# Feed-forward blocks in expert-sorted token order, with the first block's gather and norm among the last expert slots

### What is the reference?

```python
x = attention(q, k, v)                    # 4 x 8 heads x 576 x 64, masks of stride 32, -> (2304, 512)
# mixture of 8 experts, one per token
e_idx = argmax(x @ w_gate); gate_w = softmax(x @ w_gate)[e_idx]; eom = sigmoid(x @ w_output_gate)
for e in range(8):
    mask = e_idx == e
    y[mask] = gate_w[mask] * eom[mask, e] * (relu(x[mask] @ w1[e]) @ w2[e])   # 512 -> 1024 -> 512
# gated feed-forward part
n = y / sqrt(mean(y * y, -1) + 1e-6) * rms_g
g = n @ w_gate2; out = (g * sigmoid(g) * (n @ w_val)) @ w_out                 # 512 -> 1536 -> 512
```

### What does the change do?

The feed-forward part takes the tokens in the order in which the experts have them, packed without the padding of the slots. `y_rows` holds the slot row of each sorted position. A list in DRAM (`sorted_list`) holds, per sorted position, a token's scale and number: VectorE works out each token's sorted position in a chain of small operations ahead of the second expert's weights, GpSimd scatters the pairs with 18 indirect DMAs of 128 pairs of 8 bytes, two in each of the slots 2 to 10, and ScalarE loads the list back at slot 13. Sorted tile i lies in the first i + 8 slots, so a gather waits for these alone: the first block's three tiles are gathered during the slots 14 to 16, and their norm factors and norm are computed by the slots that follow. TensorE transposes the first block ahead of the last slot's second product, whose low part VectorE now takes straight from PSUM in place of GpSimd. The output rows go out by an indirect DMA, by token number, issued by GpSimd, in place of SyncE's plain stores. Index copies (`y_ids`) fall away, since every gather is written out.

```diff
+FIRST_GATHERS = [14, 15, 16]
...
-        FIRST_BANK = [7, 4, 0]
+        FIRST_BANK = [2, 3, 1]
...
-                if n == EARLY + 2:
-                    for t in range(MTT):
-                        sp.wait_ge(y_loaded[t], 16)
                 chunk(2 + n % 2, src.rearrange("(c p) n -> p c n", p=P), before=E * EC + (n - 3 if n < 2 else n - 1))
-            with sp.Fori(0, NM) as mm:
-                for t in range(MTT):
-                    row = pinned(out[bass.ds(mm * MT + t * P, P), :])
-                    sp.wait_ge(o_copied, mm * MTT + t + 1)
-                    sp.dma_start(row, o_buf[t][:, :]).then_inc(o_stored[t], 16)
...
+            def list_tokens(t):
+                pool.indirect_dma_start(out=LIST, out_offset=bass.IndirectOffsetOnAxis(list_at[:, t:t + 1], 0),
+                                        in_=pairs[:, t, :], in_offset=None).then_inc(list_stored, 16)
+            def gather_tile(i):
+                t = i % MTT
+                slots = min(i + E, SLOTS)
+                pool.wait_ge(y_stored, 16 * slots)
+                if i >= MTT:
+                    pool.wait_ge(n_tr_ready, i - MTT + 1)
+                pool.indirect_dma_start(out=y_in[:, t, :], out_offset=None, in_=YS[0:slots * P, :],
+                                        in_offset=bass.IndirectOffsetOnAxis(y_rows[:, i:i + 1], 0))\
                     .then_inc(y_loaded[t], 16)
+            def scatter_out(i):
+                t = i % MTT
+                pool.wait_ge(o_copied, i + 1)
+                pool.indirect_dma_start(out=out, out_offset=bass.IndirectOffsetOnAxis(listed[:, i, 1:2].bitcast(U32), 0),
+                                        in_=o_buf[t][:, :], in_offset=None).then_inc(o_stored[t], 16)
+            for s in range(SLOTS):
+                slot_step(s, s % 2, gather=s + 3 < SLOTS, x=s + 1 < SLOTS, pick=s + 4 < SLOTS, low=s + 1 < SLOTS)
+                if s == 2:
+                    pool.wait_ge(pairs_ready, 1)
+                if 2 <= s < 2 + NT // 2:
+                    for t in range((s - 2) * 2, (s - 1) * 2):
+                        list_tokens(t)
+                if s in FIRST_GATHERS:
+                    gather_tile(FIRST_GATHERS.index(s))
+                if s == FIRST_GATHERS[-1] + 1:
+                    pool.wait_ge(list_loaded, 16)
+                    pool.tensor_tensor(scale_sq[:, :], listed[:, :, 0], listed[:, :, 0], ALU.mult)\
+                        .then_inc(scale_sq_ready, 1)
...
+                    pool.tensor_tensor(rms[:, :].unsqueeze(2), y_in[:, :, D:D + 1], scale_sq[:, 0:MTT].unsqueeze(2),
+                                       ALU.mult).then_inc(first_mean_ready, 1)
+            for mm in range(1, NM + MTT):
+                for t in range(MTT):
+                    if mm >= MTT:
+                        scatter_out((mm - MTT) * MTT + t)
+                    if mm < NM:
+                        gather_tile(mm * MTT + t)
...
+                if s == 13:
+                    act.wait_ge(list_stored, 16 * NT)
+                    act.dma_start(listed[:, :, :], LIST.rearrange("(p t) w -> p t w", t=NT)).then_inc(list_loaded, 16)
+                if s == FIRST_GATHERS[-1] + 2:
+                    act.wait_ge(first_mean_ready, 1)
+                    act.activation(rms[:, :], rms[:, :], ACT.Sqrt, bias=eps[:, 0:1], scale=1.0 / D)\
+                       .then_inc(root_ready, 1)
...
             for t in range(MTT):
-                if t + 1 < MTT:
-                    norm_root(t + 1, slice(t + 1, t + 2))
                 copy_nT(0, 1, t)
+            store_y(SLOTS - 1)
             pass_steps(0, next_ring=0)
...
+            def last_h_low_part(half):
+                rows = slice(half * 4, half * 4 + 4)
+                dve.wait_ge(h_copied, 2 * (SLOTS - 1) + half + 1)
+                dve.tensor_tensor(h_t[:, 1, rows, :], ps[:, 4 + half, :].rearrange("p (c t) -> p c t", c=4),
+                                  h_t[:, 0, rows, :].bitcast(FP32), ALU.subtract).then_inc(h_last_low, 1)
+            dve.wait_ge(gates_in, 48)
+            norm_factor(0)
+            for t in range(MTT):
+                norm(0, t)
+            end = nc.vector.value_load(tab_end[0:1, E - 2:E - 1], min_val=1, max_val=SLOTS + 1)
+            dve.wait_ge(slots_done, end)
             for n in range(EARLY):
                 split_block(n)
+            for half in range(2):
+                last_h_low_part(half)
+            for t in range(MTT):
+                n_low_part(0, 1, t)
             dve.wait_ge(slots_done, SLOTS + 1)
             split_block(EARLY)
-            for t in range(MTT):
-                norm_factor(t, 0, t, 1)
-                norm(0, t)
-                if t > 0:
-                    n_low_part(0, 1, t - 1)
-            n_low_part(0, 1, MTT - 1)
...
-            down(SLOTS - 1, e, off)
+            last_down = lambda: down(SLOTS - 1, e, off)
...
-            pe.wait_ge(y_copied, SLOTS)
             for t in range(MTT):
                 transpose_n(0, t)
+            last_down()
             gate_val(0, 0, 1)
+            pe.wait_ge(y_copied, SLOTS)
             pass_steps(0, 1, next_ring=0)
```

More of the change, by code:

```diff
@@ L137, in build @@
         scale_sq = c("scale_sq", [P, NT])
-        dest = c("dest", [P, NT + 1], U32)
+        pos_no = c("pos_no", [P, NT])
+        y_rows = c("y_rows", [P, NT], U32)
+        list_at = c("list_at", [P, NT], U32)
+        pairs = c("pairs", [P, NT, 2])
+        listed = c("listed", [P, NT, 2])
         tab_e = c("tab_e", [1, SLOTS], I32)
@@ L143, in build @@
         warm = c("warm", [P, 1])
-        y_ids = c("y_ids", [P, MTT], U32)
+        r_hot16 = c("r_hot16", [P, NT, E], BF16)
+        r_dest = c("r_dest", [P, NT])
+        r_incl = c("r_incl", [P, E, NT])
+        r_tiles = c("r_tiles", [P, E])
+        r_start = c("r_start", [P, E])
+        m_count = c("m_count", [P, E])
+        m_end = c("m_end", [P, E])
+        m_pad = c("m_pad", [P, E])
+        m_back = c("m_back", [P, E])
+        m_each = c("m_each", [P, NT, E])
+        m_past = c("m_past", [P, NT, E - 1])
+        m_sum = c("m_sum", [P, NT])
+        m_at = c("m_at", [P, NT], U32)
+        m_lo_i = c("m_lo_i", [P, NT], U32)
+        m_hi_i = c("m_hi_i", [P, NT], U32)
+        m_lo = c("m_lo", [P, NT])
+        m_hi = c("m_hi", [P, NT])
         rms = c("rms", [P, MTT])
@@ L173, in build @@
         r_best = w("r_best", [P, NT])
-        r_hot16 = w("r_hot16", [P, NT, E], BF16)
         r_g = w("r_g", [P, NT, E])
@@ L179, in build @@
         r_eom = w("r_eom", [P, NT])
-        r_incl = w("r_incl", [P, E, NT])
         r_from = w("r_from", [P, E, NT])
         r_more = w("r_more", [P, E, NT])
-        r_tiles = w("r_tiles", [P, E])
         r_end = w("r_end", [P, E])
-        r_start = w("r_start", [P, E])
         r_pos = w("r_pos", [P, E, NT])
-        r_dest = w("r_dest", [P, NT])
+        dest = w("dest", [P, NT], U32)
         restart = w("restart", [P, E, NT])
@@ L215, in build @@
         n_t = z("n_t", [P, 2 * n_t_size], FP32R)
-        y_in = z("y_in", [P, MTT, D + 1])
-        spare = z("spare", [P, 2, D])
         act_u = z("act_u", [P, 2, MT])
@@ L222, in build @@
         o_buf = [o("o_buf0", [P, D]), o("o_buf1", [P, D]), z("o_buf2", [P, D])]
+        z.at = m.at
+        y_in = z("y_in", [P, MTT, D + 1])
         X = nc.dram_tensor("x_rows", (N, D), FP32).ap()
         YS = nc.dram_tensor("y_slots", (SLOTS * P, D + 1), FP32).ap()
+        LIST = nc.dram_tensor("sorted_list", (N, 2), FP32).ap()
         ps = nc.alloc_psum_tensor("ps", [P, 8, 512], FP32)
@@ L306, in build @@
         y_loaded = [sem(f"y_loaded{i}") for i in range(MTT)]
-        y_picked = sem("y_picked")
+        ids_set = sem("ids_set")
+        pairs_ready = sem("pairs_ready")
+        list_stored = sem("list_stored")
+        list_loaded = sem("list_loaded")
+        scale_sq_ready = sem("scale_sq_ready")
+        h_last_low = sem("h_last_low")
+        first_mean_ready = sem("first_mean_ready")
         mean_ready = sem("mean_ready")
@@ L468, in _ @@
                     src = (v_gate if name == "gate" else v_val)[:, g * 512:(g + 1) * 512]
-                if n == EARLY + 2:
-                    for t in range(MTT):
-                        sp.wait_ge(y_loaded[t], 16)
                 chunk(2 + n % 2, src.rearrange("(c p) n -> p c n", p=P), before=E * EC + (n - 3 if n < 2 else n - 1))
-            with sp.Fori(0, NM) as mm:
-                for t in range(MTT):
-                    row = pinned(out[bass.ds(mm * MT + t * P, P), :])
-                    sp.wait_ge(o_copied, mm * MTT + t + 1)
-                    sp.dma_start(row, o_buf[t][:, :]).then_inc(o_stored[t], 16)
-            for t in range(MTT):
-                sp.wait_ge(o_stored[t], 16 * NM)
         @block.gpsimd
@@ L522, in _ @@
                       allow_small_or_imprecise_dtypes=True).then_inc(cst, 1)
+            pool.iota(pos_no[:, :], [[P, NT]], base=0, channel_multiplier=1,
+                      allow_small_or_imprecise_dtypes=True).then_inc(cst, 1)
```

(123 more changed lines are left out.)

### What did one profiled run look like?

How to read it: one execution, slowest core, us unless ns; L and a number is a source line. 1 busy time by engine, 2 the same in 40 slices (tenths; PEclk the granted TensorE clock), 3 DMA queues, 4 the chain that set the end, 5 groups by cost and what they waited for, 6 DMA issues and landing times.

```text
span 968.7 us, 17081 instructions
## 1 busy us (share of the span) xinstructions
PE 923.4 (95%) x5584; PEld 808.3 (83%) x5585; DVE 448.2 (46%) x757; ACT 329.8 (34%) x771; POOL 244.3 (25%) x298
## 2 busy tenths in 40 slices
PE   9999983999999999999849999999999999999998
PEld 6888862788888888888639999999999999999997
DVE  5888878715616566281037333333333333233222
ACT  5666660444444444444322122112112122211111
POOL 2333342535546566463220000000000000000000
PEclk9999995999999999999969999999999999999999
DMA  7777862815335366162031000000001001000000
GB/s 166 180 179 179 252 241 80 318 53 217 120 134 211 130 217 205 55 209 84 22 119 44 12 23 33 12 22 32 6 16 43 0 22 43 0 0 11 23 1 33
DMA packets 94404, 90.72 MB, mean 94 GB/s; under 512 B 65088, under 2 KB 65536, under 8 KB 94368
## 3 DMA queue, kind: packets, MB, share of 16 engines
q1 hardware_dynamic: 84640, 67.68, 22.8%
q0 software_dynamic: 6128, 16.01, 5.3%
q10 hardware_dynamic: 3600, 6.57, 1.8%
HBM read 74.23 MB, written 16.00 MB: 93 GB/s over the span
## 4 chain that ended last, share of the span: by engine, by line
PE 94%; DVE 2%; ACT 1%; DMA 1%; issue 1%; POOL 0%; ACTq 0%; DVEq 0%; POOLq 0%
PE ps L1524 31%; PE ps L1542 15%; PE ps L1447 15%; PE ps L1431 15%; PE ps L1295 3%; PE ps L1273 3%; PE ps L1283 2%; PE ps L1459 2%; PE ps L1249 2%; PE ps L1407 1%; PE ps L1263 1%; PE ps L1501 1%; PE ps L1339 1%; PE ps L1351 1%; PE ps L1237 1%
## 5 line engine op out<-in xcount | busy, mean ns | idle before, releaser
L1524 PE MATMUL ps<-n_t,arena 128*128 (+1 forms) x1728 | 315.4, 337 | 1.4 <-DVE n_t L1168 1.4
L1524 PEld LDWEIGHTS ps<-n_t,arena 128*128 128x128 f32 x1728 | 305.7, 189 | 8.2 <-DVE n_t L1168 1.8
L1542 PE MATMUL ps<-arena,u_split 128*128 128x512 f32 x648 | 164.0, 397 | 0.9 <-DVE u_split L1181 0.9
L1447 PE MATMUL ps<-arena,h_t 128*128 x600 | 146.8, 399 | 3.7 <-POOL h_t L585 3.7
L1431 PE MATMUL ps<-arena,x_t 128*128 x600 | 146.9, 402 | 3.5 <-issue 1.8
L998 DVE CAST arena<-stage 128x2048 fp32r<-128x2048 f32 x39 | 66.5, 1705 | 171.9 <-PE ps L1447 167.7
L1542 PEld LDWEIGHTS ps<-arena,u_split 128*128 128x128 f32 x648 | 119.7, 188 | 24.2 <-ACT u_split L873 1.3
L1431 PEld LDWEIGHTS ps<-arena,x_t 128*128 128x128 f32 x600 | 113.9, 193 | 27.0 <-issue 4.1
L1447 PEld LDWEIGHTS ps<-arena,h_t 128*128 128x128 f32 x600 | 111.7, 190 | 29.5 <-issue 6.7
L1174 DVE TENSOR_TENSOR act_u<-act_u,ps 128x384 f32<-128x384 f32 x72 | 39.8, 553 | 185.2 <-ACT act_u L862 185.2
L585 POOL TENSOR_TENSOR h_t<-h_raw_t,h_t 128x512 fp32r<-128x512 f32 x50 | 89.3, 1788 | 129.0 <-ACT h_raw_t L798 128.6
(11 more groups left out here) (166 smaller groups left out, 870.6 us busy)
## 6 DMA issues: line engine op xcount, KB each, us to landing
stage<-in_moe_w_dram SPq DMA_DIRECT2D x30, 1024.0 KB, 5.1
y_slots<-y_out ACTq DMA_DIRECT2D x25, 256.5 KB, 2.7
x_g<-x_rows SPq DMA_DIRECT2D x18, 256.0 KB, 5.0
out_dram<-o_buf SPq DMA_DIRECT2D x18, 256.0 KB, 2.0
v_local<-in_v_dram SPq DMA_DIRECT2D x24, 128.0 KB, 3.0
stage<-in_moe_w_gate_dram SPq DMA_DIRECT2D x3, 1024.0 KB, 5.0
stage<-in_moe_w_val_dram SPq DMA_DIRECT2D x3, 1024.0 KB, 5.2
stage<-in_moe_w_out_dram SPq DMA_DIRECT2D x3, 1024.0 KB, 5.7
```

Source lines behind the costliest of these rows:

```text
L1447: last = mm_(ps[:, 6, :], h_t[:, pa, cc, :], arena[:, bass.ds(off + col, 512)], start=cc == 0 and n == 0, stop=cc == KF - 1 and n == 2)
L1524: last = mm_(ps[:, 2 * n + j % 2, 0:MT], arena[:, col:col + P], rows, start=cc == 0 and i == 0, stop=cc == KD - 1 and i == 2)
L1542: last = mm_(ps[:, 4 + t, :], u_split[:, j % 2, pa, t * P:(t + 1) * P], arena[:, at + pb * CH:at + pb * CH + 512], start=j == 0 and i == 0 ...
```

### How fast was the old version?

| | |
|---|---|
| median of 3 runs | 969.27 us |
| the profiled execution: time, span | 970.38 us, 968.7 us |
| busy over the span: PE, PEld, DVE, ACT, POOL | 95%, 83%, 46%, 34%, 25% |
| mean granted TensorE clock | 0.975 |
| 300 to 400 us (expert slots): PE, POOL busy; clock | 99.70 us, 56.76 us of 100; 1.00 |
| 486 to 500 us (turn to the feed-forward part): PE busy; clock | 2.21 us of 14; 0.66 |
| 520 to 900 us (feed-forward steps): PE, POOL busy; clock | 380.00 us, 13.96 us of 380; 1.00 |

### Faster or slower?

Slower: a run takes 1.4% more time than it did.

The change made the kernel slower: 984.15 us, the median of 4 runs (982.2 to 984.92), against 969.66 us before, now also the median of four. The ratio is 1.0144, with a 95% interval of 1.012 to 1.0167. The forecast was 949.9 us. The profiled execution has a span of 982.6 us, where the one before had 968.7.

A forecast was written before the change was run, and what follows sets the result against it. TensorE was taken to bound the kernel nearly everywhere, except at the turn from the slots to the gate products. 19.8 + 2.4 - 2.3 - 0.5 = 19.4 us gained, so 949.9 us; range 946.5 to 956.

The forecast's parts named there:

- The turn between the stages: From the last slots to the first gate product: only the slot's own chain stays, so the gate product starts 19.8 us earlier.
- its first two steps: First two gate steps, before in a low clock at 10.79 us, would take 2 x 4.19, giving 2.4 us more.
- The step that failed first: In the slots: list's scatters and VectorE's extra chain should be hidden, GpSimd being busy 57%; 0.5 us allowed.
- The rival named in the prediction: In the slots: each of 21 indirect DMAs makes TensorE wait 1.25 us, 26 in all, ending near 976 us; slower: 0.04.
- The step that failed second: At the end: three indirect output DMAs on GpSimd, 1.25 us apart, about 3.5 us to landing, give back 2.3 us.

### Why was the prediction wrong?

The kernel became 14.5 us slower (984.15 us against 969.66) where 949.9 was forecast. The main cause is the list's scatters and the first block's gathers in slots in which VectorE splits weights: they hold back the low part of x that GpSimd computes for a slot's first product, and TensorE stands still for 20.5 us in five waits. With the same 18 scatters and 3 gathers in slots without a split, and nothing else changed, the kernel took 956.6 us. The second cause is the end: 12.3 us from TensorE's last product to the span's end in place of 3.2, since GpSimd, which now issues the last stores, comes to its end late.

- **The turn between the stages was right.** The prediction said that the first gate product would follow the slots 19.8 us sooner, and that its first two steps would get 2.4 us back from a higher clock. On the chains of the two traces the stretch from the end of the last slot but one to the gate product shrank from 28.6 to 9.0 us, 19.5 less, and the two steps from 10.79 to 8.34 us. The mechanism was the one forecast: gather, norm, transposes and split left the chain, and the granted clock from 500 to 504 us rose from 0.50 to 1.00.

- **The step that failed first: the list's scatters and VectorE's extra chain "lie in slots in which GpSimd is busy 57% and should be hidden; I allow 0.5 us".** The prediction took GpSimd's idle share as room in every slot. It measured about 28 us: TensorE's last slot but one ends at 502.19 in place of 474.08. The five waits are 20.5 us of it, the lower clock behind the three longest 4.5 (7.06, 7.25 and 7.33 us for products that take 5.71), and 3.4 lie at the first slots. The share of 57% is a mean over slots of two kinds. In a slot without a split of weights by VectorE GpSimd had room for three scatters of 1.3 us from start to start, and TensorE waited for none. In a slot with one its operations take up to twice as long and more, and the low part of x ended only 1.4 us ahead of its product already before the change (225.18 against 226.57). Two scatters there took 6.4 us in place of 2.3.

- **Why they stretch.** In the trace GpSimd's subtract of 128 x 512 takes 1.28 us with VectorE idle and 2.59 beside VectorE's casts and subtracts of 128 x 2048; the cast itself takes 1.23 us alone and 2.32 beside GpSimd. The times fit two engines that take turns: GpSimd's subtract from 223.38 ends at 225.97, 1.16 us after VectorE's subtract (224.81); VectorE's cast from 224.73 ends at 227.05, 1.08 us after GpSimd's subtract; GpSimd's list scatter from 227.25 ends at 230.63, 0.12 us after VectorE's next cast. The weights' DMAs, which run in the same slots, do not do it: with 308 GB/s of DMA traffic and VectorE idle GpSimd's subtract took 1.28 us. The Trainium skill, "GPSIMD Engine Reference", section "Specifications", says that GpSimd shares its SBUF interfaces with VectorE and contends with VectorE instructions that have two SBUF inputs or run in a 2-port mode. The trace agrees: 1.28 us against 2.59. It shows besides that issuing an indirect DMA is stretched as well, from 1.00 to 3.38 us.

- **The rival named in the prediction came near for another reason.** It had every one of the 21 added DMAs hold TensorE up by 1.25 us, 26 us in all. Of the 21 only the eight in five slots did, and those by more: six scatters before three waits of 5.3 us, two gathers before two of 2.3. That the total is alike is chance: the kernel with the DMAs moved runs just as many and waits for none.

- **The step that failed second: the price of the end, 2.3 us for three output DMAs issued by GpSimd in place of SyncE.** It measured 9.1. The three issues came 1.28 us apart (1.25 forecast) and landed 2.7 us after issue (3.5 forecast); what was missed are 7 us after the last landing in which the profile shows nothing. They hang on GpSimd's coming to its end late. With the last three stores on SyncE, in sorted order, and GpSimd ending early the tail was 3.2 us and the time 975.51; with the stores on SyncE and GpSimd merely waiting for them the tail was 9.95 us (one execution); with plain stores issued by GpSimd it was 11.1 (one execution). Before the change GpSimd had nothing to do in the last 165 us of the span, so that whatever its end costs lay under the feed-forward steps. What GpSimd does in these 7 us no record shows, so the cause of this price stays open.

- **The sum closes.** In the two traces 28.1 us were lost ahead of the turn and 9.1 at the end, 22.0 were gained at the turn and its first two steps and 1.4 in the later steps: 13.8 us, where the spans differ by 13.9. With the DMAs in other slots and the last three stores on SyncE the kernel took 947.34 us (944.85 to 949.25), near the forecast of 949.9; it leaves out the last block's reorder by token number. The whole kernel, with the DMAs in other slots alone, took 956.6 us (ratio to before 0.9861).

- **A part of the first step that varies: VectorE's chain of small operations.** It takes 4.2 us ahead of the second expert's weights and was counted as hidden. In three traces of kernels with it slot 0's second product starts at 181.84 to 182.20 us, in three others at 185.89 to 186.49; before it was 182.89. In the later three VectorE's subtract of weights began just before GpSimd's first low part of x, which then took 3.2 to 3.4 us in place of 1.3 to 1.6. So the same contention costs some 4 us or nothing there. No run leaves the chain out, so that it is the chain that brings the two together is not shown.

### What carries over to other kernels?

A mean busy share says little about room for more work: look at the stretch in which the engine's operations are longest, and read there by how much its result leads the instruction that waits for it. Work put on GpSimd belongs where VectorE is not in a run of large SBUF operations, DMA issues included. An engine that takes over the last work of a program brings its own end onto the path, so the last stores are best left to the queue that ended the program before, where plain stores will do; here that was measured only with the last block's reorder left out.

### What did the hardware show that was not expected?

- GpSimd's issue of a list scatter took 0.97 to 1.03 us in slots without a weight split and 2.73 to 3.38 us beside VectorE's splits; a one-column index copy took 0.18 and 1.18 us.
- Which of the two engines began first decided which was stretched: GpSimd's low part of x took 3.22 us when it began 0.19 us after VectorE's subtract, and VectorE's subtract 3.24 in place of 2.29 when it began 0.26 us after GpSimd's.
- GpSimd's ending late put 6.8 us (a wait alone) to about 7 us (its own DMAs) at the end of the span, with no engine busy and no DMA traffic.
- An idle time of 5.3 us on TensorE was followed by a product of 7.06 to 8.56 us in the four traces with such waits, where one of 5.71 is usual; idle times of 2.3 us were followed by 5.71 to 5.75 us.
